# Packing the last 64 columns of the second expert weight into one stationary block: two passes instead of three

## The chip, the cores and the metric

The kernel runs on one core of one Trainium2 chip. The metric is the device time of one execution in microseconds (us); the median of 3 runs before the change is 893.87 us (893.85 to 896.25).

## What is computed

The program is a chain of three layers on 3072 tokens of width 320. Only the second and the third matter here:

```python
def _moe_ref(x, w_gate, w1, w2):          # x: 3072 x 320, 8 experts, 384 tokens each
    ...                                    # tokens are assigned to experts by descending logits
    for e in range(E):
        mask = assigned == e
        h = np.maximum(x[mask] @ w1[e], 0.0)     # w1[e]: 320 x 1024
        out[mask] = h @ w2[e]                    # w2[e]: 1024 x 320
def _moe2_ref(x, w_gate, w_val, w_out):
    gate = 1.0 / (1.0 + np.exp(-(x @ w_gate)))   # 320 x 1536
    val = x @ w_val
    return (gate * val @ w_out)                  # 1536 x 320
```

The first layer (an mLSTM attention) makes `x`. The assignment is sequential: which tokens an expert gets depends on the experts that were filled before it.

## The kernel before

**Two stages.** The attention comes first, then eight experts, one after the other (`expert(p, more)` exists once for each engine). Experts 1 to 5 are one hardware loop (`Fori(1, E - 2)`); expert 0 has the same body ahead of it, and 6 and 7 follow. A full body (`more is True`, experts 0 to 5) also chooses the tokens of a later expert, in small steps that are written by hand between the large matmuls. Expert 6 has only the end of that choice and expert 7 none.

**Numbers in two parts.** Matmuls take rounded fp32r operands. So weights and activations are each split into a high and a low part, and a product takes three passes: high by high, high weight by low activation, low weight by high activation. A stationary block is 128 x 128 of a weight; what moves is the activation, 128 x 384 tokens. ScalarE makes a high part by a copy, VectorE the low part by a subtraction from the same source.

**The second matmul of an expert (`ffn_out`, line 1239).** The 320 columns of w2 make three output blocks `j`: columns 0 to 127, 128 to 255, and a tail of 64. The tail is loaded twice by a second DMA (line 759), so that block 2 is 128 columns wide, with the 64 outputs standing on both halves of the partitions. Each block takes 8 contraction steps `k` by three passes, so 24 matmuls, and 72 in all. The result goes from PSUM `ps[j]` to `x2_hi[:, j]` (ScalarE, line 1057) and `x2_lo[:, j]` (VectorE, line 938). The doubling is used by the next layer: in `blocks` (line 1217) a contraction of 320 takes 3 + 3 passes for its two full parts (a = 0, 1) and 2 for the tail (a = 2), whose stationary block holds the high weights on partitions 0 to 63 and the low ones on 64 to 127. The order is a = 0, 1, 2; the first such block of an expert waits for the first two splits before its first pass and for the third one ahead of its seventh pass.

**The order of work around it.** TensorE's order within an expert is: `ffn_in` for m = 2 to 7, `ffn_out` for j = 0, 1, 2, then 12 rounds of gate block, value block and output rows (line 1262), then the first two `ffn_in` of the next expert. The choice of tokens is a binary-like descent of six levels n. In a full body level n does this around large block n (the blocks are numbered through; the three of `ffn_out` are n = 2, 3, 4):

```python
ffn_out(p, j, 0, M1 // 2)
mid(n)      # spread(r, n - 1): one matmul, L1182; waits for VectorE's count_full (L842)
ffn_out(p, j, M1 // 2, M1)
end(n)      # count(r, n): 24 small matmuls, L1176; waits for VectorE's thresholds (L835), in two halves
```

VectorE runs in strict order the counterpart: `early(n)` is `count_full(n - 1)` (line 842, which waits for the count of the level before), then comes `x2_part(p, j - 1)` (line 938, for the block that ended before), then `late(n)`: `descend(n - 1)` (lines 852 and 853, which wait for the spread) and `thresholds(n)` (lines 831 and 835). Dependent steps on VectorE are separated by a wait on a semaphore of its own.

**Weights.** w2 comes in pieces of 3, 3 and 2 row blocks into `raw` (double buffered), is split by ScalarE (line 722) and VectorE (line 732) during rounds 4 to 10 of the 12 of the expert before, and is complete well ahead of its `ffn_out`.

Of the kernel before, what the change touches and what calls it, by code (L numbers as in the profile page):

```python
# [6 lines left out]
F32 = mybir.dt.float32  # L7
F32R = mybir.dt.float32r
BF16 = mybir.dt.bfloat16
I32 = mybir.dt.int32  # L10
ALU = mybir.AluOpType
ACT = mybir.ActivationFunctionType
AX = mybir.AxisListType
P = 128


def need(eng, sem, value):

    if not (isinstance(value, int) and value <= 0):
        eng.wait_ge(sem, value)  # L20
# [528 lines left out]
def experts(nc, held, ctx, w1, w2, w_gate, w_val, w_out, x_dram, out, const, logits):  # L549
# [28 lines left out]
    def sb(name, shape, dt):  # L578
        return ctx.enter_context(nc.sbuf_tensor(name, shape, dt))
# [5 lines left out]
    def sem(name):  # L585
        return held.enter_context(nc.semaphore(name))


    Wgv = kept("Wgv", [P, 2, 5, F2], F32R)
    RAW = 3 * XW  # L590
    raw = kept("raw", [P, 2, RAW], F32)

    act8 = kept("act8", [P, NT, E], F32)
# [34 lines left out]
    idx_out = kept("idx_out", [P, TT], I32)  # L628
    Wo = sb("Wo", [P, M2, 2, DM], F32R)
    W1 = sb("W1", [P, 5, F1], F32R)  # L630
    W2 = sb("W2", [P, M1, 2, XW], F32R)

    x_hi = sb("x_hi", [P, 3, CAP], F32R)
    x_lo = sb("x_lo", [P, 3, CAP], F32R)
# [42 lines left out]
    EXPERT_PIECES = [("w1", a, 0, 0) for a in (2, 0, 1)] + [("w2", k0, min(3, M1 - k0), 0) for k0 in range(0, M1, 3)]  # L677

    def n_dmas(piece):
        return 2 if piece[0] == "w2" or (piece[0] == "w1" and piece[1] == 2) or (piece[0] == "gv" and piece[2] == 2) else 1  # L680

    n_shared, n_expert = len(SHARED_PIECES), len(EXPERT_PIECES)
    n_beside = 10
# [19 lines left out]
    def piece_views(piece, s):  # L703

        kind, a, b, c = piece
        if kind == "gv":
            cols = slice(c * HALF, (c + 1) * HALF)
            src = raw[:, s, 0:HALF]
            return (Wgv[:, a, 2 * b, cols], Wgv[:, a, 2 * b + 1, cols] if b < 2 else None, src)
        if kind == "out":  # L710
            src = raw[:, s, 0:3 * DM].rearrange("p (f n) -> p f n", f=3)
            return Wo[:, a:a + 3, 0, :], Wo[:, a:a + 3, 1, :], src
        if kind == "w1":
            return W1[:, 2 * a, :], W1[:, 2 * a + 1, :] if a < 2 else None, raw[:, s, 0:F1]
        src = raw[:, s, 0:b * XW].rearrange("p (k n) -> p k n", k=b)
        return W2[:, a:a + b, 0, :], W2[:, a:a + b, 1, :], src

    def split_hi(act, p, n):
        piece = (SHARED_PIECES if p is None else EXPERT_PIECES)[n]
# [4 lines left out]
    def split_lo(eng, p, n):  # L724
        piece = (SHARED_PIECES if p is None else EXPERT_PIECES)[n]
        eng.wait_ge(wt_hi, pieces_before(p, n) + 1)
        need(eng, wt_lo, pieces_before(p, n))
        hi, lo, src = piece_views(piece, n % 2)
        if lo is None:
# [7 lines left out]
    def load(sp, p, n, w1_row=None, w2_row=None):  # L737
        need(sp, wt_hi, pieces_before(p, n) - 1)
        need(sp, wt_lo, pieces_before(p, n) - 1)
        kind, a, b, c = (SHARED_PIECES if p is None else EXPERT_PIECES)[n]  # L740
        s = n % 2
        inc = raw_in[s]
        if kind in ("gv", "w1"):
            blk, width = (b, HALF) if kind == "gv" else (a, F1)
            for r0 in ((0, TAIL) if blk == 2 else (0,)):
                rows = TAIL if blk == 2 else P
                if kind == "gv":
                    src = (w_gate, w_val)[a][blk * P:blk * P + rows, c * HALF:(c + 1) * HALF]
                else:
                    src = w1_rows[bass.ds(w1_row + blk * P, rows), :]  # L750
                sp.dma_start(raw[r0:r0 + rows, s, 0:width], src).then_inc(inc, 16)
        elif kind == "out":
            sp.dma_start(raw[:, s, 0:3 * DM].rearrange("p (f n) -> p f n", f=3),
                         w_out[a * P:(a + 3) * P, :].rearrange("(f p) n -> p f n", p=P)).then_inc(inc, 16)
        else:
            dst = raw[:, s, 0:b * XW].rearrange("p (k n) -> p k n", k=b)
            src = w2_rows[bass.ds(w2_row + a * P, b * P), :].rearrange("(k p) n -> p k n", p=P)
            sp.dma_start(dst[:, :, 0:DM], src).then_inc(inc, 16)
            sp.dma_start(dst[:, :, DM:XW], src[:, :, DM - TAIL:DM]).then_inc(inc, 16)


    def sync(sp):
# [31 lines left out]
    def vector(dve, finished):  # L794
# [141 lines left out]
        def x2_part(p, j):  # L936
            dve.wait_ge(x2_hi_ready, 3 * p + j + 1)
            dve.tensor_tensor(x2_lo[:, j, :], ps[j][:, 0:CAP], x2_hi[:, j, :].bitcast(F32),  # L938
                              ALU.subtract).then_inc(x2_lo_ready, 1)
# [101 lines left out]
    def scalar(act, finished):  # L1041
# [12 lines left out]
        def x2_part(p, j):  # L1054
            act.wait_ge(f2_done, 3 * p + j + 1)
            need(act, v_done, M2 * p)
            act.activation(x2_hi[:, j, :], ps[j][:, 0:CAP], ACT.Copy).then_inc(x2_hi_ready, 1)

        def sigmoid(p, f):
            s = f % 2  # L1060
# [108 lines left out]
    def tensor(pe):  # L1169
# [38 lines left out]
        def blocks(out_ap, parts, cols, hi, lo, last_ready=None):  # L1208

            passes = []  # L1210
            for a in range(2):
                passes += [(2 * a, hi, a), (2 * a, lo, a), (2 * a + 1, hi, a)]
            passes += [(4, hi, 2), (4, lo, 2)]
            for k, (w, x, a) in enumerate(passes):
                if a == 2 and hi is x and last_ready is not None:
                    pe.wait_ge(*last_ready)
                ins = pe.matmul(out_ap, parts(w, cols), x[:, a, :], start=(k == 0), stop=(k == len(passes) - 1))  # L1217
            return ins

# [11 lines left out]
        def ffn_out(p, j, k0, k1):  # L1231
            cols = slice(j * P, (j + 1) * P)
            if k0 == 0:
                pe.wait_ge(wt_lo, n_shared + n_expert * (p + 1))
            for k in range(k0, k1):
                if k == 0 or k > j + 4:
                    pe.wait_ge(h_lo_ready, M1 * p + max(k, j + 4) + 1)
                for n, (w, x) in enumerate(((0, h_hi), (0, h_lo), (1, h_hi))):
                    ins = pe.matmul(ps[j][:, 0:CAP], W2[:, k, w, cols], x[:, k, :], start=(k == 0 and n == 0),  # L1239
                                    stop=(k == M1 - 1 and n == 2))  # L1240
# [25 lines left out]
        def expert(p, more):  # L1266
            r = p + 1

            def mid(n):
                if more:  # L1270
                    if more is True and 0 < n <= NPASS:
                        spread(r, n - 1)
                    if n == NPASS + 1:
                        ranks(r)

            def end(n):
                if more:
                    if more is True and n < NPASS:
                        count(r, n)
                    if n == NPASS + 3:  # L1280
                        compact(r)

            n = 0
            for m in range(2, M1):
                ffn_in(p, m)
                if m in (2, 5):
                    mid(n)
                if m in (4, 7):
                    end(n)
# [151 lines left out]
```

## Time and profile before

| what | value |
|---|---|
| median of 3 runs | 893.87 us |
| the profiled execution: its own time / its span | 893.91 / 892.1 us |
| TensorE busy with matmuls | 815.9 us, 91% of the span |
| VectorE busy | 531.5 us, 60% |
| ScalarE busy | 295.0 us, 33% |
| GpSimd busy | 132.5 us, 15% |
| DMA moved | 62.63 MB |

The span is the profiled execution from its first to its last instruction; the execution's own time is 1.8 us longer. A matmul's listed duration is that of one pipelined instruction (0.33 us for 384 columns), while the next one starts 0.17 us after it; so the starts tell the cost, not the durations. A row of the timeline gives the start in us, the length in us, the engine, the line, the operation, output and inputs, and how many instructions the row merges.

### The profile page before, as it was taken

To read this page: it belongs to the slowest core of one execution; us is meant where nothing else is said; L and a number is where in the kernel's file an instruction comes from. 1 tells how busy PE (TensorE), PEld (TensorE's weight loads), DVE (VectorE), ACT (ScalarE), POOL (GpSimd) and SP (SyncE) were. 2 spreads that over 40 slices of the span, in tenths; PEclk is the share of its full clock that TensorE was granted. 3 is DMA by queue.
4 is the path that set the end of the run, shared out by engine and by line. 5 is a ranking of instruction groups with operands and counts; after the bars stand their busy time and mean duration, and the time that the engine had idled before them with its cause. 6 is when DMAs were issued, how large, how long until landed. Compare 5 with 4: busy or idle time off the path is not lost.

```text
span 892.1 us, 17736 instructions
## 1 busy us (share of the span) xinstructions
PE 815.9 (91%) x6536; PEld 781.4 (88%) x6536; DVE 531.5 (60%) x1351; ACT 295.0 (33%) x554; POOL 132.5 (15%) x155
## 2 busy tenths in 40 slices
PE   3999999942499999999999999999999999999994
PEld 2999999931499999999999999999999999999994
DVE  6578787777757645764674576457656742652221
ACT  4345545420313421342143125213421432342221
POOL 4334333332100110101010101101010101101001
PEclk9999999975599999999999999999999999999998
DMA  6678778332401400320130014003201300230000
GB/s 114 130 147 170 167 151 170 86 98 72 141 1 49 121 23 2 102 68 22 47 103 18 22 47 121 22 0 97 71 22 47 103 18 23 82 88 23 1 1 22
DMA packets 135458, 62.63 MB, mean 70 GB/s; under 512 B 115120, under 2 KB 128688, under 8 KB 135408
## 3 DMA queue, kind: packets, MB, share of 16 engines
q1 hardware_dynamic: 132720, 53.31, 25.1%
q0 software_dynamic: 2688, 8.65, 2.7%
q8 instruction: 32, 0.52, 0.3%
q14 instruction: 18, 0.15, 0.0%
HBM read 52.90 MB, written 9.04 MB: 69 GB/s over the span
## 4 chain that ended last, share of the span: by engine, by line
PE 86%; DVE 9%; issue 2%; ACT 1%; DMA 1%; POOL 1%; ACTq 0%; DVEq 0%; SPq 0%; POOLq 0%
PE ps L1217 37%; PE psOut L1262 13%; PE ps L1239 12%; PE psI L465 5%; PE psR L1176 3%; PE psS L454 3%; PE psT L436 3%; PE psJ L471 2%; PE psX L497 2%; DVE shared L835 2%; PE psE L446 1%; PE psU L481 1%; PE psX L490 1%; PE psR L1205 1%; DVE theta L831 1%
## 5 line engine op out<-in xcount | busy, mean ns | idle before, releaser
L1217 PE MATMUL ps<-x_hi,Wgv 128*128 128x384 f32 x960 | 265.9, 341 | 0.2
L1217 PE MATMUL ps<-x_lo,Wgv 128*128 128x384 f32 x576 | 193.7, 336 | 0.0
L1217 PEld LDWEIGHTS ps<-x_hi,Wgv 128*128 128x128 f32 x960 | 175.2, 188 | 0.9 <-DVE x_lo L938 0.9
L1262 PE MATMUL psOut<-Wo,h_hi 128*128 128x320 f32 x576 | 127.8, 308 | 0.0
L1074 ACT ACTIVATE h_hi<-ps 128x384 fp32r<-128x384 f32 x96 | 47.2, 492 | 208.1 <-DVE ps L945 208.1
L1217 PEld LDWEIGHTS ps<-x_lo,Wgv 128*128 128x128 f32 x576 | 108.3, 188 | 0.0
L1239 PE MATMUL ps<-h_hi,W 128*128 128x384 f32 x384 | 105.1, 344 | 0.0
L1262 PEld LDWEIGHTS psOut<-Wo,h_hi 128*128 128x128 f32 x576 | 98.9, 188 | 0.0
L1217 PE MATMUL ps<-x_hi,W 128*128 128x384 f32 x320 | 89.9, 346 | 7.3 <-DVE h_lo L950 6.7
L1262 PE MATMUL psOut<-Wo,h_lo 128*128 128x320 f32 x288 | 88.9, 309 | 0.0
L945 DVE TENSOR_TENSOR ps<-prod,ps 128x384 f32<-128x384 f32 x96 | 53.6, 559 | 43.6 <-PE ps L1217 41.3
L950 DVE TENSOR_TENSOR h_lo<-ps,h_hi 128x384 fp32r<-128x384 f32 x96 | 53.3, 556 | 40.1 <-ACT h_hi L1074 40.1
L1138 POOL DMA_INDIRECT shared<-x_dram,idx x24 | 27.0, 1125 | 325.7 <-DVE idx L922 320.9
L1239 PEld LDWEIGHTS ps<-h_hi,W 128*128 128x128 f32 x384 | 70.4, 188 | 0.0
L1148 POOL DMA_INDIRECT out_dram<-y,idx_out x24 | 23.6, 983 | 300.1 <-ACT y L1079 295.2
L1217 PEld LDWEIGHTS ps<-x_hi,W 128*128 128x128 f32 x320 | 59.8, 191 | 9.2 <-DVE h_lo L950 6.8
L933 DVE SCALAR_TENSOR_TENSOR h_lo<-ps,h_hi 128x384 fp32r<-128x384 f32 x64 | 34.4, 554 | 53.8 <-ACT h_hi L1052 53.8
L1066 ACT ACTIVATE prod<-ps 128x384 f32<-128x384 f32 x96 | 47.2, 492 | 57.3 <-PE ps L1217 57.2
L732 DVE TENSOR_TENSOR W<-raw,W 128x1024 fp32r<-128x1024 f32 (+3 forms) x48 | 58.7, 1223 | 11.4 <-ACT W L722 9.0
L1217 PE MATMUL ps<-x_lo,W 128*128 128x384 f32 x192 | 65.4, 341 | 0.0
L1239 PE MATMUL ps<-h_lo,W 128*128 128x384 f32 x192 | 64.5, 336 | 0.0
L722 ACT ACTIVATE W<-raw 128x1024 fp32r<-128x1024 f32 (+2 forms) x48 | 50.6, 1055 | 23.2 <-DMA raw<-in_moe_w_dram 23.2
(181 smaller groups left out, 1247.0 us busy)
## 6 DMA issues: line engine op xcount, KB each, us to landing
raw<-in_moe_w_dram SPq DMA_DIRECT2D x16, 512.0 KB, 4.0
raw<-in_moe_w_dram SPq DMA_DIRECT2D x16, 480.0 KB, 3.7
raw<-in_moe_w_dram SPq DMA_DIRECT2D x16, 256.0 KB, 3.9
q_raw<-in_q_dram SPq DMA_DIRECT2D x24, 160.0 KB, 2.7
k_raw<-in_k_dram SPq DMA_DIRECT2D x24, 160.0 KB, 3.1
v_aug<-in_v_dram SPq DMA_DIRECT2D x24, 160.0 KB, 3.5
o_raw<-in_o_gate_dram SPq DMA_DIRECT2D x24, 160.0 KB, 3.5
x_dram<-x_sb SPq DMA_DIRECT2D x24, 160.0 KB, 2.0
```

The lines of the kernel that those rows point to most:

```text
L465: ins = pe.matmul(within[:, h, 0:DV], prob[:, h * P:(h + 1) * P], v_aug[:, j, h, :], start=True, stop=True)
L722: act.activation(hi, src, ACT.Copy).then_inc(wt_hi, 1)
L732: eng.tensor_tensor(lo, src, hi.bitcast(F32), ALU.subtract).then_inc(wt_lo, 1)
L933: dve.scalar_tensor_tensor(h_lo[:, m, :], ps[m % 4][:, 0:CAP], 0.0, h_hi[:, m, :].bitcast(F32), ALU.max, ALU.subtract).then_inc(h_lo_ready, 1)
L945: dve.tensor_tensor(ps[2 * s + 1][:, 0:CAP], prod[:, s, :], ps[2 * s + 1][:, 0:CAP], ALU.mult).then_inc(prod_ready, 1)
L950: dve.tensor_tensor(h_lo[:, s, :], ps[2 * (f % 2) + 1][:, 0:CAP], h_hi[:, s, :].bitcast(F32), ALU.subtract).then_inc(p_lo_ready, 1)
L1066: act.activation(prod[:, s, :], ps[2 * s][:, 0:CAP], ACT.Sigmoid).then_inc(sig_ready, 1)
L1074: act.activation(h_hi[:, PS + f % SLOTS, :], ps[2 * (f % 2) + 1][:, 0:CAP], ACT.Copy).then_inc(p_hi_ready, 1)
L1138: pool.indirect_dma_start(out=xg[:, t, :], out_offset=None, in_=x_dram, in_offset=bass.IndirectOffsetOnAxis(ap=idx[:, t:t + 1], axis=0)).t ...
L1217: ins = pe.matmul(out_ap, parts(w, cols), x[:, a, :], start=(k == 0), stop=(k == len(passes) - 1))
L1239: ins = pe.matmul(ps[j][:, 0:CAP], W2[:, k, w, cols], x[:, k, :], start=(k == 0 and n == 0), stop=(k == M1 - 1 and n == 2))
L1262: ins = pe.matmul(psOut[t][:, 0:DM], x[:, PS + s, cols], Wo[:, f, w, :], start=(f == 0 and n == 0), stop=(f == M2 - 1 and n == 2))
```

## The change

`ffn_out` takes three blocks q instead of j: q = 0 is now the tail, q = 1 and q = 2 are the two full blocks. The stationary block of the tail holds the 64 high columns beside the 64 low ones, so that two passes (moving high, moving low) do what three did; high and low results stand on partitions 0 to 63 and 64 to 127 of `ps[0]`. VectorE moves the lower half beside the upper one (through `prod`, which is free then) and adds them (`tail_sum`), ScalarE makes the high part of 64 partitions, VectorE copies it to the other 64 partitions, subtracts for the low part, and copies that one as well. The first gate block goes through its contraction in the order a = 0, 2, 1, as all gate and value blocks do. The tail of w2 is not loaded twice any more; its low part is written by a VectorE instruction of its own.

```diff
-    RAW = 3 * XW
+    RAW = max(3 * DM, F1)
-    W2 = sb("W2", [P, M1, 2, XW], F32R)
+    W2 = sb("W2", [P, M1, 2 * DM], F32R)
...
+        if piece[0] == "w2":
+            eng.tensor_tensor(lo[:, :, 0:TAIL], src[:, :, DM - TAIL:], hi[:, :, DM - TAIL:].bitcast(F32), ALU.subtract)
+            lo, src, hi = lo[:, :, TAIL:], src[:, :, 0:DM - TAIL], hi[:, :, 0:DM - TAIL]
...
-            sp.dma_start(dst[:, :, 0:DM], src).then_inc(inc, 16)
-            sp.dma_start(dst[:, :, DM:XW], src[:, :, DM - TAIL:DM]).then_inc(inc, 16)
+            sp.dma_start(dst, w2_rows[bass.ds(w2_row + a * P, b * P), :].rearrange("(k p) n -> p k n", p=P)).then_inc(inc, 16)
...
+        def tail_sum(p):
+            dve.wait_ge(f2_done, 3 * p + 1)
+            need(dve, prod_ready, M2 * p)
+            dve.tensor_copy(prod[0:TAIL, 0, :], ps[0][TAIL:P, 0:CAP]).then_inc(tail_moved, 1)
+            dve.wait_ge(tail_moved, p + 1)
+            dve.tensor_tensor(ps[0][0:TAIL, 0:CAP], ps[0][0:TAIL, 0:CAP], prod[0:TAIL, 0, :], ALU.add).then_inc(tail_summed, 1)
+        def x2_part(p, q):
+            if q == 0:
+                tail_sum(p)
+            dve.wait_ge(x2_hi_ready, 3 * p + q + 1)
+            if q == 0:
+                dve.tensor_copy(x2_hi[TAIL:P, 2, :], x2_hi[0:TAIL, 2, :].bitcast(F32))
+                dve.tensor_tensor(x2_lo[0:TAIL, 2, :], ps[0][0:TAIL, 0:CAP], x2_hi[0:TAIL, 2, :].bitcast(F32),
+                                  ALU.subtract).then_inc(tail_low, 1)
+                dve.wait_ge(tail_low, p + 1)
+                dve.tensor_copy(x2_lo[TAIL:P, 2, :], x2_lo[0:TAIL, 2, :].bitcast(F32)).then_inc(x2_lo_ready, 1)
+            else:
+                dve.tensor_tensor(x2_lo[:, q - 1, :], ps[q][:, 0:CAP], x2_hi[:, q - 1, :].bitcast(F32),
+                                  ALU.subtract).then_inc(x2_lo_ready, 1)
...
+            if q == 0:                                                   # ScalarE
+                act.wait_ge(tail_summed, p + 1)
+                act.activation(x2_hi[0:TAIL, 2, :], ps[0][0:TAIL, 0:CAP], ACT.Copy).then_inc(x2_hi_ready, 1)
...
+            if q == 0:                                                   # TensorE, ffn_out
+                passes = ((slice(2 * P, 3 * P), h_hi), (slice(2 * P, 3 * P), h_lo))
+            else:
+                cols, low = slice((q - 1) * P, q * P), slice(3 * P + (q - 1) * P, 3 * P + q * P)
+                passes = ((cols, h_hi), (cols, h_lo), (low, h_hi))
...
-                   (x2_lo_ready, 3 * p + 3) if f == 0 and g == 0 else None).then_inc((g_done, v_done)[g], 1)
+                   (x2_lo_ready, 3 * p + 3) if f == 0 and g == 0 else None, (0, 2, 1)).then_inc((g_done, v_done)[g], 1)
```

## Rows read from the trace of the kernel before

**Rows 1.** The page: engines' busy time, TensorE's granted clock in 40 slices.
```profile
PE 815.9 (91%) x6536; PEld 781.4 (88%) x6536; DVE 531.5 (60%) x1351; ACT 295.0 (33%) x554; POOL 132.5 (15%) x155
...
PEclk9999999975599999999999999999999999999998
```

**Rows 2.** The page: chain that ended last, shares of the span by line.
```profile
PE ps L1217 37%; PE psOut L1262 13%; PE ps L1239 12%; PE psI L465 5%; PE psR L1176 3%; PE psS L454 3%; PE psT L436 3%; PE psJ L471 2%; PE psX L497 2%; DVE shared L835 2%; PE psE L446 1%; PE psU L481 1%; PE psX L490 1%; PE psR L1205 1%; DVE theta L831 1%
```

**Rows 3.** Busy time by stretch: PE, PEld, DVE, ACT, POOL, clock, DMA share, GB/s.
```profile
417.00:438.00 21.00, 21.00 (x213) 19.43 (x210) 11.14 (x39) 2.89 (x8) 0.00 (x0) 1.00 0.00 0
```

**Rows 4.** Chain in order of time, experts 3, 4, 6: start, length, what.
```profile
489.36 4.19 PE ps L1217 x24
...
571.36 4.19 PE ps L1217 x24
...
743.70 12.50 PE ps L1239 x72
```

**Rows 5.** Timeline of TensorE, ffn_out and first gate block of expert 2.
```profile
417.26 0.42 PE L1239 MATMUL ps<-h_hi,W 128*128 128x384 f32 x1
...
419.46 0.18 PE L1182 MATMUL psR<-ident_bf,n_full 128*128 128x8 bf16 x1
...
421.70 0.77 PE L1176 MATMUL psR<-shared,pref 128*128 128x31 bf16 x24
422.32 0.42 PE L1239 MATMUL ps<-h_hi,W 128*128 128x384 f32 x1
...
426.73 0.77 PE L1176 MATMUL psR<-shared,pref 128*128 128x31 bf16 x24
...
432.37 0.42 PE L1217 MATMUL ps<-x_hi,Wgv 128*128 128x384 f32 x1
...
433.32 0.51 PE L1217 MATMUL ps<-x_hi,Wgv 128*128 128x384 f32 x2
```

**Rows 6.** Timeline of VectorE, the same stretch.
```profile
418.23 0.08 DVE L842 DVE_READ_ACCUMULATOR full<-psR 128x1 bf16 x1
419.68 0.17 DVE L852 TENSOR_REDUCE digit<-psR 128x1 int32<-128x8 f32 x1 [1.37 <-PE psR L1182]
...
420.41 1.00 DVE L835 TENSOR_TENSOR shared<-best,theta 128x372 bf16<-128x372 f32 x2
422.50 0.19 DVE L842 TENSOR_SCALAR_CACHE_REDUCE full<-psR 128x31 bf16<-128x31 f32 x1 [1.09 <-PE psR L1176]
...
422.62 0.55 DVE L938 TENSOR_TENSOR x_lo<-ps,x_hi 128x384 fp32r<-128x384 f32 x1
...
432.48 0.56 DVE L938 TENSOR_TENSOR x_lo<-ps,x_hi 128x384 fp32r<-128x384 f32 x1 [0.99 <-ACT x_hi L1057]
```

**Rows 7.** Timeline of ScalarE, the same stretch.
```profile
431.95 0.49 ACT L1057 ACTIVATE x_hi<-ps 128x384 fp32r<-128x384 f32 x1 [4.54 <-PE ps L1239]
```

**Rows 8.** Groups of VectorE by line and shape: count, busy us, mean ns.
```profile
L276 DVE COPY num<-psI 128x328 f32<-128x328 f32 x4 | 2.0, 499 | 7.2 <-PE psI L465 7.2
...
L920 DVE COPY id_parts<-psR 128x6 f32<-128x6 f32 x8 | 1.3, 157 | 0.6 <-PE psR L1194 0.6
```

**Rows 9.** Timeline of VectorE: back-to-back subtractions; one-source operation on 63 and 31 columns.
```profile
414.62 0.32 DVE L831 TENSOR_SCALAR theta<-thr_tab,base,to_float 128x63 int32<-128x63 int32 x1
...
416.69 1.48 DVE L933 SCALAR_TENSOR_TENSOR h_lo<-ps,h_hi 128x384 fp32r<-128x384 f32 x3
...
420.08 0.30 DVE L831 TENSOR_SCALAR theta<-thr_tab,base,to_float 128x31 int32<-128x31 int32 x1
```

**Rows 10.** Timeline of VectorE, then of TensorE, first gate block of expert 6.
```profile
756.75 0.56 DVE L938 TENSOR_TENSOR x_lo<-ps,x_hi 128x384 fp32r<-128x384 f32 x1 [3.60 <-ACT x_hi L1057]
...
757.64 0.34 PE L1217 MATMUL ps<-x_lo,Wgv 128*128 128x384 f32 x1
```

**Rows 11.** Groups of VectorE by shape: splits of w1 and w2.
```profile
L732 DVE TENSOR_TENSOR W<-raw,W 128x1152 fp32r<-128x1152 f32 x16 | 21.7, 1354 | 2.1 <-DVE base L821 1.0 <-ACT W L722 1.0
...
L732 DVE TENSOR_TENSOR W<-raw,W 64x1024 fp32r<-64x1024 f32 x8 | 9.8, 1223 | 1.3 <-ACT W L722 1.1
```

More of the change, by code:

```diff
@@ L664, in experts @@
     h_done, h_hi_ready, h_lo_ready = sem("h_done"), sem("h_hi_ready"), sem("h_lo_ready")
+    tail_moved, tail_summed, tail_low = sem("tail_moved"), sem("tail_summed"), sem("tail_low")
     f2_done, x2_hi_ready, x2_lo_ready = sem("f2_done"), sem("x2_hi_ready"), sem("x2_lo_ready")
@@ L679, in n_dmas @@
     def n_dmas(piece):
-        return 2 if piece[0] == "w2" or (piece[0] == "w1" and piece[1] == 2) or (piece[0] == "gv" and piece[2] == 2) else 1
+        return 2 if (piece[0] == "w1" and piece[1] == 2) or (piece[0] == "gv" and piece[2] == 2) else 1
     n_shared, n_expert = len(SHARED_PIECES), len(EXPERT_PIECES)
@@ L714, in piece_views @@
             return W1[:, 2 * a, :], W1[:, 2 * a + 1, :] if a < 2 else None, raw[:, s, 0:F1]
-        src = raw[:, s, 0:b * XW].rearrange("p (k n) -> p k n", k=b)
-        return W2[:, a:a + b, 0, :], W2[:, a:a + b, 1, :], src
+        src = raw[:, s, 0:b * DM].rearrange("p (k n) -> p k n", k=b)
+        return W2[:, a:a + b, 0:DM], W2[:, a:a + b, DM:], src
     def split_hi(act, p, n):
@@ L728, in split_lo @@
         hi, lo, src = piece_views(piece, n % 2)
-        if lo is None:
+        if piece[0] == "w2":
+            eng.tensor_tensor(lo[:, :, 0:TAIL], src[:, :, DM - TAIL:], hi[:, :, DM - TAIL:].bitcast(F32), ALU.subtract)
+            lo, src, hi = lo[:, :, TAIL:], src[:, :, 0:DM - TAIL], hi[:, :, 0:DM - TAIL]
+        elif lo is None:
             hi, src = hi[TAIL:P], src[TAIL:P]
@@ L755, in load @@
         else:
-            dst = raw[:, s, 0:b * XW].rearrange("p (k n) -> p k n", k=b)
-            src = w2_rows[bass.ds(w2_row + a * P, b * P), :].rearrange("(k p) n -> p k n", p=P)
-            sp.dma_start(dst[:, :, 0:DM], src).then_inc(inc, 16)
-            sp.dma_start(dst[:, :, DM:XW], src[:, :, DM - TAIL:DM]).then_inc(inc, 16)
+            dst = raw[:, s, 0:b * DM].rearrange("p (k n) -> p k n", k=b)
+            sp.dma_start(dst, w2_rows[bass.ds(w2_row + a * P, b * P), :].rearrange("(k p) n -> p k n", p=P)).then_inc(inc, 16)
     def sync(sp):
@@ L934, in h_part @@
                                      ALU.subtract).then_inc(h_lo_ready, 1)
[L936 to L939, printed above, removed]
+        def tail_sum(p):
[17 more added lines that the diff above has]
+                                  ALU.subtract).then_inc(x2_lo_ready, 1)
         def product(p, f):
@@ L1052, in h_part, with x2_part @@
             act.activation(h_hi[:, m, :], ps[m % 4][:, 0:CAP], ACT.Relu).then_inc(h_hi_ready, 1)
-        def x2_part(p, j):
-            act.wait_ge(f2_done, 3 * p + j + 1)
+        def x2_part(p, q):
             need(act, v_done, M2 * p)
-            act.activation(x2_hi[:, j, :], ps[j][:, 0:CAP], ACT.Copy).then_inc(x2_hi_ready, 1)
+            if q == 0:
+                act.wait_ge(tail_summed, p + 1)
+                act.activation(x2_hi[0:TAIL, 2, :], ps[0][0:TAIL, 0:CAP], ACT.Copy).then_inc(x2_hi_ready, 1)
+            else:
+                act.wait_ge(f2_done, 3 * p + q + 1)
+                act.activation(x2_hi[:, q - 1, :], ps[q][:, 0:CAP], ACT.Copy).then_inc(x2_hi_ready, 1)
         def sigmoid(p, f):
@@ L1206, in turn_x, with blocks @@
             ins.then_inc(xt_done, 1)
[L1208 to L1213, printed above, removed]
+        def blocks(out_ap, parts, cols, hi, lo, last_ready=None, order=(0, 1, 2)):
+            passes, waited = [], last_ready is None
+            for a in order:
+                passes += [(4, hi, 2), (4, lo, 2)] if a == 2 else [(2 * a, hi, a), (2 * a, lo, a), (2 * a + 1, hi, a)]
             for k, (w, x, a) in enumerate(passes):
-                if a == 2 and hi is x and last_ready is not None:
+                if a == order[2] and not waited:
                     pe.wait_ge(*last_ready)
+                    waited = True
                 ins = pe.matmul(out_ap, parts(w, cols), x[:, a, :], start=(k == 0), stop=(k == len(passes) - 1))
@@ L1229, in ffn_in, with ffn_out @@
                    (x_lo_ready, 3 * p + 3) if m == 0 else None).then_inc(h_done, 1)
-        def ffn_out(p, j, k0, k1):
-            cols = slice(j * P, (j + 1) * P)
+        def ffn_out(p, q, k0, k1):
+            if q == 0:
+                passes = ((slice(2 * P, 3 * P), h_hi), (slice(2 * P, 3 * P), h_lo))
+            else:
+                cols, low = slice((q - 1) * P, q * P), slice(3 * P + (q - 1) * P, 3 * P + q * P)
+                passes = ((cols, h_hi), (cols, h_lo), (low, h_hi))
             if k0 == 0:
@@ L1235, in ffn_out @@
             for k in range(k0, k1):
[L1236 to L1240, printed above, removed]
+                if k == 0 or k > q + 4:
+                    pe.wait_ge(h_lo_ready, M1 * p + max(k, q + 4) + 1)
+                for n, (cols, x) in enumerate(passes):
+                    ins = pe.matmul(ps[q][:, 0:CAP], W2[:, k, cols], x[:, k, :], start=(k == 0 and n == 0),
+                                    stop=(k == M1 - 1 and n == len(passes) - 1))
             if k1 == M1:
@@ L1290, in expert @@
                     n += 1
-            for j in range(3):
-                ffn_out(p, j, 0, M1 // 2)
+            for q in range(3):
+                ffn_out(p, q, 0, M1 // 2)
                 mid(n)
-                ffn_out(p, j, M1 // 2, M1)
+                ffn_out(p, q, M1 // 2, M1)
                 end(n)
```

## The prediction

> **What bounds the kernel now.** The first view is the page's busy time: TensorE's matmuls fill 91% of the span, the next engine 60%, and the granted clock stands at its upper level (2.4 GHz) for all but the slices where the first stage hands over to the second [rows 1]. The second is the chain that ended last: TensorE's lines head it, and the line that the change shortens, L1239, is 12% of it, about 107 us; VectorE's thresholds L835 are on it with 2% [rows 2]. The third is the busy time of the stretch in which an expert with token choice runs `ffn_out`: TensorE has no idle time there (21.00 of 21.00 us) and VectorE is at half, at clock 1.00 [rows 3]. So a matmul taken out there is worth its whole spacing, until VectorE comes late. The chain in order of time gives the spacing: 72 matmuls of `ffn_out` in 12.50 us, 0.1736 us each [rows 4]. The last view is the timeline of the three engines in that stretch; it shows who just makes it in time.
>
> **What is removed.** Eight of 72 matmuls per expert: 8 x 0.1736 = 1.39 us, and for eight experts 11.1 us. All of it is on the path.
>
> **What is added on TensorE.** The first gate block now waits for the last split ahead of its sixth pass, no longer its seventh.
> - Experts 6 and 7 do wait there. The split ended at 757.31 and the held seventh pass started at 757.47 (one spacing before 757.64) [rows 10]: 0.16 us from a VectorE end to the matmul; I use 0.15. The release comes at the same time after the last block, with one more pass behind it: 0.17 us lost in each of the two.
> - Experts 0 to 5 have a count (24 small matmuls) ahead of the gate block. The sixth pass starts at 433.32, the split ends at 433.04 and can release TensorE at 433.19 [rows 5, 6]: 0.13 us to spare, cost nothing. If the split came over 0.13 us later against TensorE, it would cost that excess.
>
> **Block q = 0 in a full expert.** It shortens the cover of the token choice. Before, the block starts at 417.26, the spread comes at 419.46, `digit` follows 0.22 later at 419.68, and the count starts at 421.70, 2.24 us after the spread [rows 5, 6]. Each half of the block loses four matmuls, 0.69 us.
> - Spread: at 418.77. What it waits for was there at 418.31 [rows 6]: no wait.
> - `digit` at 418.99. The thresholds start 0.73 later, and two halves take 1.00 (420.41 less 419.68 and the length of that row [rows 6]): the first ends 1.27 (two operations overlap by some 0.08, so one is 0.54) and the second 1.73 us after `digit`, at 420.26 and 420.72; TensorE can go at 420.41 and 420.87.
> - The count would start at 420.32 and reach its second half 0.31 later (it takes 0.62 [rows 5]). So it waits 0.09 and 0.15: **0.24 us**. q = 1 starts at 421.18 instead of 422.32.
>
> **Block q = 1 in a full expert.** Here stands the new work, between `count_full` and `digit`; VectorE executes in order, so `digit`, the thresholds and, behind them, TensorE's count are queued behind it. VectorE's subtraction ended here at 423.17, and the matching `digit` came a spacing of block to spread (2.20) and 0.22 after 422.32, at 424.74 [rows 5, 6]: 1.57 us of idle time, and that is the cover.
> - `count_full` 0.18 after the block starts, the next instruction 0.12 later (422.50, 422.62 [rows 6]): the move from PSUM starts at 421.48. A PSUM copy of 328 columns takes 0.499 us [rows 8]; the subtraction of 384, from PSUM as well, 0.55 to 0.56 [rows 6], so a copy of 384 takes 0.56. It ends at 422.04.
> - 0.04 for a wait on an own semaphore or from ScalarE (431.95 + 0.49 to 432.48 [rows 6, 7]). The addition, like the subtraction of the same form, 0.56: 422.08 to 422.64. ScalarE's copy 0.49 [rows 7]: 422.68 to 423.17. VectorE goes on at 423.21. TensorE's q = 1 does not care, since it writes another bank; but VectorE stands still meanwhile.
> - Copy of the high part from SBUF to SBUF, subtraction 0.56, 0.04, copy of the low part. The trace has no such copy. Upper end: one column a cycle like a subtraction, three of which take 1.48, so 0.46 from start to start [rows 9]. Lower end: the 0.16 of a 6-column copy [rows 8]. The nearest row in kind, one source in SBUF, takes 0.32 for 63 columns and 0.30 for 31 [rows 9], 0.6 ns a column; on top of the 6-column copy's 0.16 that is 0.39 for 384, and a follower starts some 0.09 before the end (0.55 less 0.46). I take 0.30. Subtraction 423.51 to 424.07, second copy 424.11, `digit` at 424.41.
> - Unhindered, `digit` would stand at 421.18 + 2.20 + 0.22 = 423.60; it is 0.81 late. The second thresholds release TensorE at 424.41 + 1.73 + 0.15 = 426.29; the count starts at 421.18 + 4.41 = 425.59 and wants its second half at 425.90. Lost: **0.39 us**.
>
> VectorE's fp32 copies from SBUF to SBUF can run at two columns a cycle, with a fixed part of 58 cycles at 0.96 GHz, says the Trainium skill ("VectorE: DVE Perf Modes", the modes and the cycle table). By that a copy would take an estimated 0.26 us instead of my 0.39, and the whole would come out some 1.5 us lower, within my range. The slope of [rows 9] speaks for it, on few columns.
>
> **Block q = 2** starts about 0.75 us earlier than before, with VectorE's work as it was (two subtractions' order unchanged), so nothing more is lost.
>
> **Loading of w2.** One DMA less per piece; ScalarE's copy is a sixth narrower; VectorE's split of 1152 columns (1.35 us [rows 11]) becomes one of 192 and one of 768, so 192 columns less and one instruction more. This lies beside TensorE's rounds, well ahead of `ffn_out`: nothing. If it did get later, the gate rounds would have to wait for `product`, behind the split.
>
> **Sum.** A full expert gains 1.39 - 0.24 - 0.39 = 0.76, six give 4.6; the last two give 1.39 - 0.17 = 1.22 each, 2.4. Together 7.0 us from the profiled execution's 893.91: **886.9 us**. The median of the runs shown, 893.87, is the same to 0.04.
>
> **Bounds.** Both SBUF copies at 0.46: `digit` 0.32 later, gain 0.44 a full expert, total 5.0, 888.9 us. Both at 0.16: 0.28 earlier, gain 1.04, total 8.7, 885.2 us.
>
> **Rivals.**
> - *Slow copies* (20%): the upper end, 888.9 us. For it: no row of an SBUF copy, and the next wide VectorE rows go at a column a cycle. Against it: the slope of [rows 9].
> - *All hidden* (9%): the count does not wait, as its release is faster than I read or the thresholds need only part of what I gave them. 11.1 less 0.35: 883.1 us. Against it: 0.24 at q = 0 follows from rows alone, and the thresholds are already on the chain [rows 2].
> - *No change* (5%): 0.7 us more in VectorE's sequence at q = 1 eats the full experts' gain, 2.4 us of the last two remain, 891.5 us; or the removed passes come back elsewhere. Against it: TensorE has no idle time that could be moved [rows 3].
> - *Slower* (3%): the three copies that cross from one half of the partitions to the other cost two cycles a column. The PSUM one takes 0.40 more and each SBUF one 0.60, 1.6 us in all before `digit`. Then a full expert loses 0.84, six lose 5.0, less the 2.4 of the last two: 896.5 us. It decides once the sequence is 1.16 us longer than my sum. For it: no row moves data between partitions on VectorE. Against it: nothing in the trace prices a start on another partition; a split of 64 partitions, on the upper half of both sides, costs what one of 128 does: 1.22 us for 1024 columns on 64 partitions, 1.35 for 1152 on 128 [rows 11], 1 ns a column apart.
>
> **Chances.** My forecast has 63%. A measurement of this kernel can tell 0.3% (2.7 us) from no change, so 891.2 is the border: faster takes the forecast, slow copies and all hidden, 92%; same 5%; slower 3%. Range: from just above all hidden to past slow copies with some 0.1 us more per full expert, 883.5 to 889.5; about 17% is left out.
>
> **What would show it.** L1239 has 512 matmuls. Expert 7's `ffn_out` takes 64 x 0.1736 = 11.1 us. In full experts q = 0 to q = 1 takes 3.9 us instead of 5.06, q = 1 to q = 2 5.4 instead of 5.02; `digit` of q = 1 stands right behind the second copy, without idle time; the waits list L1176 behind L835 with 0.6 us per full expert; the period of the loop falls from 82.00 [rows 4] to 81.24 us. The prediction is wrong if that wait is missing or above 1.2 us, if the first gate block of a full expert waits too, or if the period does not fall.

## The result, and the profile after

The changed kernel takes 887.62 us (median of 5 runs, 886.07 to 889.63), the kernel before 893.87 us (5 runs beside it, 892.54 to 896.25). The ratio is 0.9924, 95% interval 0.9907 to 0.9941, so by the ratio some 6.8 us less, between 5.3 and 8.3 (6.3 by the two medians). The prediction was 886.9 us, within 883.5 to 889.5.

The profiled execution took 889.63 us with a span of 887.8 us, only 4.3 us under the profiled execution of before. Its first `ffn_out` began at 255.3 us instead of 253.2: the attention stage ahead of the experts was 2.1 us longer there. That part scatters from run to run (below), so the experts' part is compared by itself: from the first `ffn_out` to the end 632.5 us, before 638.9. That is 6.4 us.

The page of the changed kernel, engines and chain by line, against [rows 1, 2]:

```profile
PE 809.0 (91%) x6472; PEld 772.4 (87%) x6472; DVE 544.4 (61%) x1407; ACT 291.5 (33%) x554; POOL 133.1 (15%) x155
...
PE ps L1243 37%; PE psOut L1293 13%; PE ps L1270 8%; PE psI L465 4%; PE psR L1202 4%; PE psS L454 3%; PE psT L436 3%; PE psX L497 2%; PE psJ L471 2%; DVE shared L839 2%; PE psE L446 1%; PE psU L481 1%; PE psX L490 1%; DVE theta L835 1%; PE psR L1231 1%
```

TensorE issues 64 matmuls less. Its `ffn_out` (L1270, before L1239) falls from 12% to 8% of the chain, which is more than the passes removed: at one place of each full expert the chain now runs over VectorE instead. What TensorE waits for in the experts' part (a view of all waits from 262 us on: us in total, times, longest), first before, then after; L1202 is the count's matmul, before L1176:

```profile
PE ps L1217 <- DVE h_lo L950: 6.7, 6, 1.2
...
PE ps L1243 <- DVE h_lo L972: 6.3, 6, 1.1
PE psR L1202 <- DVE shared L839: 1.7, 6, 0.3
PE ps L1243 <- DVE x_lo L960: 0.7, 2, 0.3
```

The wait of the count for the thresholds is new, once in each of six full experts. The list gives 0.28 us each. It counts from the listed end of the matmul in front (0.34 us long), so it misses the time up to there and what the count loses inside itself; the starts below give the whole.

The chain in order of time, against [rows 4] (loop period, and the bare `ffn_out` of expert 6):

```profile
489.33 4.19 PE ps L1243 x24
...
570.66 4.19 PE ps L1243 x24
...
741.66 11.11 PE ps L1270 x64
```

The period is 81.33 us, before 82.00; 64 matmuls take 11.11 us, 0.1736 each as before. The timeline of TensorE in expert 2 shows what the three blocks take, against [rows 5]:

```profile
417.91 0.42 PE L1270 MATMUL ps<-h_hi,W 128*128 128x384 f32 x1
...
419.42 0.18 PE L1208 MATMUL psR<-ident_bf,n_full 128*128 128x8 bf16 x1
...
420.97 0.92 PE L1202 MATMUL psR<-shared,pref 128*128 128x31 bf16 x24
421.74 0.43 PE L1270 MATMUL ps<-h_hi,W 128*128 128x384 f32 x1
...
423.92 0.18 PE L1208 MATMUL psR<-ident_bf,n_full 128*128 128x8 bf16 x1
...
426.60 0.92 PE L1202 MATMUL psR<-shared,pref 128*128 128x31 bf16 x24 [0.28 <-DVE shared L839]
427.37 0.43 PE L1270 MATMUL ps<-h_hi,W 128*128 128x384 f32 x1
...
432.40 0.42 PE L1243 MATMUL ps<-x_hi,Wgv 128*128 128x384 f32 x1
```

Block q = 0 takes 3.83 us (before 5.06), q = 1 5.63 us (before 5.02), q = 2 5.03 us as before. A count takes 0.92 us on the row, where it took 0.77: the rows fit a count that stands with its first half done and waits for the second half of the thresholds. So 1.39 us went, and 0.16 and 0.61 us came back. VectorE at q = 1, against [rows 6]:

```profile
421.93 0.19 DVE L846 TENSOR_SCALAR_CACHE_REDUCE full<-psR 128x31 bf16<-128x31 f32 x1 [0.56 <-PE psR L1202]
422.05 0.09 DVE L846 DVE_READ_ACCUMULATOR full<-psR 128x1 bf16 x1
422.16 0.56 DVE L944 COPY prod<-ps 64x384 f32<-64x384 f32 x1
422.75 0.56 DVE L946 TENSOR_TENSOR ps<-ps,prod 64x384 f32<-64x384 f32 x1
423.92 0.35 DVE L954 CAST x_hi<-x_hi 64x384 fp32r<-64x384 f32 x1 [0.61 <-ACT x_hi L1080]
424.29 0.55 DVE L955 TENSOR_TENSOR x_lo<-ps,x_hi 64x384 fp32r<-64x384 f32 x1
424.88 0.35 DVE L958 CAST x_lo<-x_lo 64x384 fp32r<-64x384 f32 x1
425.26 0.17 DVE L856 TENSOR_REDUCE digit<-psR 128x1 int32<-128x8 f32 x1
```

`digit` (L856) has no idle time in front of it any more. It stands at 425.26, 1.12 us after the 424.14 at which the spread (423.92 plus 0.22) would have let it start. The only idle time in the sequence is 0.61 us for ScalarE's copy.

### The profile page after: what moved, and what is told of

The parts are those of the page before. It is cut to its first block, busy times and chain, and to the rows that moved or that the text cites. A ratio compares the mean times of both kernels' runs of the same rounds, so it can differ in the third digit from the quotient of the medians.

```text
span 887.8 us, 17584 instructions
## 1 busy us (share of the span) xinstructions
PE 809.0 (91%) x6472; PEld 772.4 (87%) x6472; DVE 544.4 (61%) x1407; ACT 291.5 (33%) x554; POOL 133.1 (15%) x155
## 4 chain that ended last, share of the span: by engine, by line
PE 82%; DVE 12%; issue 3%; ACT 1%; DMA 1%; POOL 1%; DVEq 0%; ACTq 0%; SPq 0%; POOLq 0%
PE ps L1243 37%; PE psOut L1293 13%; PE ps L1270 8%; PE psI L465 4%; PE psR L1202 4%; PE psS L454 3%; PE psT L436 3%; PE psX L497 2%; PE psJ L471 2%; DVE shared L839 2%; PE psE L446 1%; PE psU L481 1%; PE psX L490 1%; DVE theta L835 1%; PE psR L1231 1%
## 5 line engine op out<-in xcount | busy, mean ns | idle before, releaser
L1243 PE MATMUL ps<-x_hi,Wgv 128*128 128x384 f32 x960 | 281.1, 342 | 0.7 <-DVE x_lo L960 0.7
L1270 PE MATMUL ps<-h_hi,W 128*128 128x384 f32 x320 | 93.0, 346 | 0.0
L1270 PE MATMUL ps<-h_lo,W 128*128 128x384 f32 x192 | 64.5, 336 | 0.0
L1270 PEld LDWEIGHTS ps<-h_hi,W 128*128 128x128 f32 x320 | 59.0, 189 | 0.0
L1202 PEld LDWEIGHTS psR<-shared,pref 128*128 128x128 bf16 x1008 | 32.1, 99 | 30.2 <-issue 20.1
L1202 PE MATMUL psR<-shared,pref 128*128 128x31 bf16 (+2 forms) x1008 | 38.3, 186 | 21.0 <-DVE shared L839 21.0
```

The costliest lines, as they stand in the source:

```text
L1202: ins = pe.matmul(psR[:, LEVELS[n]], pref_cols[:, t * E:t * E + P], above[:, t, LEVELS[n]], start=(t == 0), stop=(t == NT - 1))
L1270: ins = pe.matmul(ps[q][:, 0:CAP], W2[:, k, cols], x[:, k, :], start=(k == 0 and n == 0), stop=(k == M1 - 1 and n == len(passes) - 1))
```

## The experiments

Two theories are told apart. **A**: what came back is the time that VectorE's new sequence at q = 1 and the shorter q = 0 make TensorE's counts wait. **B**: it came back since the shorter block pulls the token choice together, whatever VectorE does at q = 1. The lengths below are from each kernel's profile (expert 2 for the blocks, the mean over four loop rounds for the period); the ratio is to the kernel before, run on the same chip.

| kernel | q = 0 | q = 1 | q = 2 | period | median us (runs) | ratio, 95% |
|---|---|---|---|---|---|---|
| before | 5.06 | 5.02 | 5.03 | 82.00 | 893.87 (5) | |
| changed | 3.83 | 5.63 | 5.03 | 81.32 | 887.62 (5) | 0.9924, 0.9907 to 0.9941 |
| changed, again | 3.83 | 5.63 | 5.05 | 81.35 | 887.44 (5) | 0.9919, 0.9905 to 0.9933 |
| copies behind the thresholds | 3.83 | 5.05 | 5.03 | 80.72 | 884.93 (4) | 0.9885, 0.9868 to 0.9901 |
| no sum, no copies | 3.83 | 5.05 | 5.02 | 80.75 | 884.19 (4) | 0.9872, 0.9854 to 0.9890 |
| third pass kept | 5.06 | 5.61 | 5.04 | 82.54 | 897.56 (11) | 1.0039, 1.0024 to 1.0053 |
| one more copy | 3.83 | 5.89 | 5.05 | 81.63 | 889.54 (5) | 0.9941, 0.9928 to 0.9955 |
| copies on ScalarE | 3.83 | 5.03 | 5.03 | 80.67 | 883.95 (4) | 0.9878, 0.9863 to 0.9894 |
| copies read as fp32r | 3.83 | 5.63 | 5.03 | 81.31 | 887.01 (6) | 0.9921, 0.9905 to 0.9937 |
| ScalarE, spread after 3 steps | 3.66 | 5.03 | 5.02 | 80.53 | 883.45 (6) | 0.9877, 0.9858 to 0.9897 |
| one more copy, to the other half | 3.83 | 5.89 | 5.04 | 81.56 | 891.05 (6) | 0.9958, 0.9943 to 0.9974 |

**The same kernel again.** No edit.

> The changed kernel once more, beside the others on one chip. Both theories: the median 887.6 us, 6.3 below the kernel before, and in the experts' part the same intervals as in its first profile: q = 0 to q = 1 3.83 us, q = 1 to q = 2 5.63, loop period 81.33 us. If the first stage (up to the first ffn_out) was 2.1 us later than before by chance, its length will scatter here and in the runs beside it; if the change lengthens it, it will be about 2 us later in every kernel with the change.

Median, blocks and period came again. The first `ffn_out` began at 251.6 us, 3.7 us earlier than in the first profile of the same kernel. In the other kernels below it lay between 252.4 and 255.1. So the length of the first stage is scatter, and a single profile's span can't judge a change of this size; the period of the loop can.

**The copies behind the thresholds.**

```diff
-            if q == 0:
-                tail_sum(p)
...
                 early(n)
-                if j > 0:
-                    x2_part(p, j - 1)
+                if j == 1:
+                    tail_sum(p)
+                if j == 2:
+                    x2_part(p, 1)
                 late(n)
+                if j == 1:
+                    x2_part(p, 0)
```

> tail_sum stays where it is, but the two copies and the subtraction of the tail move behind descend and thresholds on VectorE. Theory A (the sequence between count_full and digit at q = 1 makes TensorE's count wait): tail_sum ends 0.8 us before the spread is there, so digit comes 0.22 after the spread as before the change, q = 1 to q = 2 takes 5.02 us again, the period falls by 0.56 to 0.6 us to 80.75, and the time by 3.5 us to about 884.1. Theory B (the count waits since the shorter q = 0 pulled the whole token choice together, whatever stands on VectorE at q = 1): the wait of 0.6 us stays, period 81.3, 887.6 us.

VectorE in expert 2 of this kernel:

```profile
421.24 0.56 DVE L946 TENSOR_TENSOR ps<-ps,prod 64x384 f32<-64x384 f32 x1
422.64 0.17 DVE L856 TENSOR_REDUCE digit<-psR 128x1 int32<-128x8 f32 x1 [0.84 <-PE psR L1210]
...
424.40 0.35 DVE L952 CAST x_hi<-x_hi 64x384 fp32r<-64x384 f32 x1
```

`digit` waits for the spread again (0.84 us idle), the copies follow the thresholds, and q = 1 takes 5.05 us. The work is the same, only its place is another, and 0.58 us of the 0.61 are gone. Theory B falls. The period fell by 0.60 us and the median by 2.5 us against the changed kernel beside it (887.44), less than the 3.5 expected but with both scattering by a us or more.

**Passes alone.** The tail is split as the other blocks are; the sum of the halves and the copies are left out.

```diff
-            if q == 0:
-                tail_sum(p)
...
+                dve.tensor_tensor(x2_lo[:, 2, :], ps[0][:, 0:CAP], x2_hi[:, 2, :].bitcast(F32),
+                                  ALU.subtract).then_inc(x2_lo_ready, 1)
...
-                act.wait_ge(tail_summed, p + 1)
-                act.activation(x2_hi[0:TAIL, 2, :], ps[0][0:TAIL, 0:CAP], ACT.Copy).then_inc(x2_hi_ready, 1)
+                act.wait_ge(f2_done, 3 * p + 1)
+                act.activation(x2_hi[:, 2, :], ps[0][:, 0:CAP], ACT.Copy).then_inc(x2_hi_ready, 1)
```

> Leaves out the sum of the two halves and both copies: the tail is split over all 128 partitions by one ScalarE copy and one VectorE subtraction, as before the change, with the two passes kept. So it prices the removed passes alone. Theory A: 1.39 us less per expert, less 0.16 of wait at the count of q = 0 in six experts and less 0.23 in the gate block of the last two: period 80.77 us, 9.7 us in all, about 884.1 us. Theory B: q = 1 to q = 2 stays at 5.6 us and the time near 887.6.

Period 80.75 and 884.19 us: the same as with the copies behind the thresholds. So with the right place the whole sequence on VectorE costs TensorE nothing.

**The new work alone.** A third pass for the tail again.

```diff
-                passes = ((slice(2 * P, 3 * P), h_hi), (slice(2 * P, 3 * P), h_lo))
+                passes = ((slice(2 * P, 3 * P), h_hi), (slice(2 * P, 3 * P), h_lo), (slice(2 * P, 3 * P), h_hi))
```

> The tail gets a third pass again (high by high once more, so that its sum is not the reference's), all new work on VectorE stays. It prices that work alone. Theory A: q = 0 takes 5.06 us again, q = 1 to q = 2 stays at 5.6, period 82.6 us, and the last two experts pay 0.23 us each: about 4.1 us slower than the kernel before, 898 us. Theory B: with the cover of q = 0 back the wait at q = 1 goes too, period 82.0, 894.3 us.

TensorE in expert 2 of this kernel:

```profile
421.81 0.77 PE L1202 MATMUL psR<-shared,pref 128*128 128x31 bf16 x24
422.43 0.42 PE L1270 MATMUL ps<-h_hi,W 128*128 128x384 f32 x1
...
427.27 0.92 PE L1202 MATMUL psR<-shared,pref 128*128 128x31 bf16 x24 [0.28 <-DVE shared L839]
428.04 0.43 PE L1270 MATMUL ps<-h_hi,W 128*128 128x384 f32 x1
```

The count behind q = 0 takes its 0.77 us again, as there is cover, and the one behind q = 1 waits as before. Without the saved passes the change loses 3.5 us (0.39% by the ratio, 0.24 to 0.53%). Both halves of theory A are seen apart: the 0.16 us belongs to the shorter block, the 0.6 us to VectorE's sequence.

**One more copy.**

```diff
                 dve.tensor_copy(x2_hi[TAIL:P, 2, :], x2_hi[0:TAIL, 2, :].bitcast(F32))
+                dve.tensor_copy(prod[0:TAIL, 1, :], x2_hi[0:TAIL, 2, :].bitcast(F32))
```

> One more SBUF copy of 64 x 384 directly behind the first (into a tile that is free then). Theory A: every 0.1 us of this sequence costs TensorE 0.1 us in six experts: the copy takes 0.35 us and its follower starts 0.37 after it, digit comes 0.37 later, q = 1 to q = 2 takes 6.0 us, period 81.7, 2.2 us more in all, about 889.8 us. Theory B: no change, 887.6 us.

VectorE in expert 2 of this kernel:

```profile
422.40 0.35 DVE L954 CAST x_hi<-x_hi 64x384 fp32r<-64x384 f32 x1 [0.61 <-ACT x_hi L1081]
422.77 0.35 DVE L955 COPY prod<-x_hi 64x384 f32<-64x384 f32 x1
423.04 0.54 DVE L956 TENSOR_TENSOR x_lo<-ps,x_hi 64x384 fp32r<-64x384 f32 x1
```

The added copy lasts 0.35 us, but its follower starts 0.27 us after it, and q = 1 grew by 0.26: what is put into the sequence is paid one for one. The size was expected as 0.37, and that miss led to the two experiments on copies below.

**The copies on ScalarE.**

```diff
-                dve.tensor_copy(x2_hi[TAIL:P, 2, :], x2_hi[0:TAIL, 2, :].bitcast(F32))
...
-                dve.wait_ge(tail_low, p + 1)
-                dve.tensor_copy(x2_lo[TAIL:P, 2, :], x2_lo[0:TAIL, 2, :].bitcast(F32)).then_inc(x2_lo_ready, 1)
...
+                act.wait_ge(x2_hi_ready, 3 * p + 1)
+                act.activation(x2_hi[TAIL:P, 2, :], x2_hi[0:TAIL, 2, :].bitcast(F32), ACT.Copy)
+                act.wait_ge(tail_low, p + 1)
+                act.activation(x2_lo[TAIL:P, 2, :], x2_lo[0:TAIL, 2, :].bitcast(F32), ACT.Copy).then_inc(x2_lo_ready, 1)
```

> The two SBUF copies go to ScalarE, which is idle here; tail_sum and the subtraction stay on VectorE ahead of descend. Theory A: digit comes 0.75 us earlier, so 0.37 late instead of 1.12; the count bears about 0.5 late without waiting (1.12 less the 0.61 lost), so it does not wait: q = 1 to q = 2 5.02 us, period 80.75, about 884.1 us, the same as with the copies behind the thresholds. Rival C (ScalarE's copies are slow or hold back the copy of q = 1 and with it VectorE): the wait stays at over 0.3 us, above 885.9 us.

ScalarE, then VectorE, in expert 2 of this kernel:

```profile
419.76 0.48 ACT L1077 ACTIVATE x_hi<-ps 64x384 fp32r<-64x384 f32 x1 [5.43 <-DVE ps L946]
420.28 0.53 ACT L1079 ACTIVATE x_hi<-x_hi 64x384 fp32r<-64x384 f32 x1
420.87 0.52 ACT L1081 ACTIVATE x_lo<-x_lo 64x384 fp32r<-64x384 f32 x1
...
420.28 0.55 DVE L954 TENSOR_TENSOR x_lo<-ps,x_hi 64x384 fp32r<-64x384 f32 x1 [0.61 <-ACT x_hi L1077]
420.76 0.15 DVE L856 TENSOR_REDUCE digit<-psR 128x1 int32<-128x8 f32 x1
```

A copy is slower there (0.52 against 0.35 us), but it stands beside VectorE's work, on an engine that is idle here. `digit` comes right behind the subtraction, some 0.26 us late, and the count does not wait: the slack is there, as theory A has it.

**Copies that read fp32r.**

```diff
-                dve.tensor_copy(x2_hi[TAIL:P, 2, :], x2_hi[0:TAIL, 2, :].bitcast(F32))
+                dve.tensor_copy(x2_hi[TAIL:P, 2, :], x2_hi[0:TAIL, 2, :])
...
-                dve.tensor_copy(x2_lo[TAIL:P, 2, :], x2_lo[0:TAIL, 2, :].bitcast(F32)).then_inc(x2_lo_ready, 1)
+                dve.tensor_copy(x2_lo[TAIL:P, 2, :], x2_lo[0:TAIL, 2, :]).then_inc(x2_lo_ready, 1)
```

> The two SBUF copies read their source as fp32r instead of fp32, so that VectorE need not convert. In the trace a converting copy of 64 x 384 held its follower for 0.37 us, a plain one (fp32 to fp32) for 0.27. Theory A1 (the conversion is what keeps the follower back): digit comes 0.2 us earlier, q = 1 to q = 2 takes 5.43 us, period 81.13, about 886.4 us. Theory A2 (the follower waits since it reads what the copy wrote, or because of the move to other partitions): 0.37 stays, 5.63 us, 887.6 us.

VectorE in expert 2 of this kernel:

```profile
421.43 0.36 DVE L954 CAST x_hi<-x_hi 64x384 fp32r<-64x384 f32 x1 [0.61 <-ACT x_hi L1080]
421.80 0.55 DVE L955 TENSOR_TENSOR x_lo<-ps,x_hi 64x384 fp32r<-64x384 f32 x1
```

Inconclusive: the trace shows the instruction as a CAST from f32 all the same, with its follower 0.37 us after it. It tests neither A1 nor A2.

**A copy to the other half.**

```diff
                 dve.tensor_copy(x2_hi[TAIL:P, 2, :], x2_hi[0:TAIL, 2, :].bitcast(F32))
+                dve.tensor_copy(prod[TAIL:P, 1, :], x2_hi[0:TAIL, 2, :].bitcast(F32))
```

> The kernel with one more SBUF copy, this time fp32 to fp32 but into the other 64 partitions. It tells what makes the follower of the two copies start only after their end. If it is the move to other partitions, the follower starts 0.37 us after this copy; if it is the conversion to fp32r (the added copy within the same partitions held its follower for 0.27), 0.27 us. The period is 81.6 (0.27) or 81.7 us (0.37); the total tells no difference, the timeline does.

VectorE in expert 2 of this kernel:

```profile
424.19 0.35 DVE L954 CAST x_hi<-x_hi 64x384 fp32r<-64x384 f32 x1 [0.61 <-ACT x_hi L1081]
424.47 0.35 DVE L955 COPY prod<-x_hi 64x384 f32<-64x384 f32 x1
424.83 0.55 DVE L956 TENSOR_TENSOR x_lo<-ps,x_hi 64x384 fp32r<-64x384 f32 x1
```

The follower of the plain copy into the other half starts after 0.36 us, so conversion is not what holds it. The converting copy itself, which held its follower for 0.36 or 0.37 us in every other kernel that has it, now holds it for 0.28: its follower goes from half to half as well. The period, 81.56 us, fits; the median, 891.05 us, is 1.5 us above that of the kernel with the copy in the same half (run on another chip; the ratios are 0.9958 and 0.9941), which the loop does not explain and which I leave open (the first `ffn_out` of its profile began at 255.1 us).

**The spread after three steps.** On top of the copies on ScalarE.

```diff
-                ffn_out(p, q, 0, M1 // 2)
+                cut = 3 if q == 0 else M1 // 2
+                ffn_out(p, q, 0, cut)
                 mid(n)
-                ffn_out(p, q, M1 // 2, M1)
+                ffn_out(p, q, cut, M1)
```

> Copies on ScalarE, and the spread comes after three of the eight steps of block q = 0 instead of four. It tests the other term, the 0.16 us that the count behind q = 0 waits since that block got shorter. Theory A: VectorE gets the spread 0.35 us earlier (it had what it needs 0.47 before), the thresholds are ready when the count comes, q = 0 to q = 1 takes 3.67 instead of 3.83 us, period 80.5, about 0.9 us below the kernel with the copies on ScalarE, 883.0 us. Rival: q = 0 to q = 1 stays 3.83, as the spread now waits for count_full itself.

TensorE in expert 2 of this kernel:

```profile
416.18 0.42 PE L1271 MATMUL ps<-h_hi,W 128*128 128x384 f32 x1
...
417.34 0.18 PE L1209 MATMUL psR<-ident_bf,n_full 128*128 128x8 bf16 x1
...
419.23 0.77 PE L1203 MATMUL psR<-shared,pref 128*128 128x31 bf16 x24
419.84 0.42 PE L1271 MATMUL ps<-h_hi,W 128*128 128x384 f32 x1
```

The count takes 0.77 us again and the block 3.66 us. The period fell by 0.14 us against the copies on ScalarE alone. The medians (883.95 and 883.45) and the ratios (0.9878 and 0.9877) of the two can't be told apart, so this step is shown by the timeline only. With that the full experts pay for no wait of this change, and 883.45 us is the lowest of all kernels tried: some 4 us under the changed kernel, 10.6 us by the medians (894.0 beside it; ratio 0.9877) under the one before.

## Why the prediction was right, and where a term was off

- **The removed passes** are worth 0.1736 us each and 1.39 us per expert: 12.50 us became 11.11 in expert 6, and the kernel without the sum gives them back.
- **The release of TensorE** was put 0.15 us after the end of what VectorE does, and this was a wrong reading of [rows 10]: it took the matmul behind the held one as one spacing (0.17 us) away. The chain in order of time of the kernel before has the held pass of expert 6 at 757.36, only 0.05 us after the split's end at 757.31, and 0.28 us ahead of the next one (757.64). The changed kernel has the same two distances (753.93, 753.98, 754.26; its rows stand below).

```profile
757.36 6.16 PE ps L1217 x34
```

The counts agree. At q = 0 the thresholds end at 421.37 (420.37 and 1.00) and the count's second half takes 0.31, and q = 1 starts at 421.74: so the release came 0.06 after their end.

```profile
420.37 1.00 DVE L839 TENSOR_TENSOR shared<-best,theta 128x372 bf16<-128x372 f32 x2
```

- **The wait behind q = 0** was put at 0.24 us and is 0.16. The place was right, and the kernel with the earlier spread removes just this. The 0.09 for the first half is missing: with the release at 0.06 the count starts on time, and only the 0.15 of its second half is left.
- **The wait behind q = 1** was put at 0.39 us and is 0.61. This is the term that was mis-sized. `digit` was forecast 0.81 us late and is 1.12. That is 0.31 more, and the earlier release takes 0.09 off: 0.39 + 0.31 - 0.09 is the 0.61 measured. So two wrong terms worked against each other, and part of the closeness of the total is luck. ScalarE's copy (0.48), the move (0.56), the addition (0.56) and the subtraction (0.55) took what the rows had said; the missing 0.3 us lies at the seams, between the end of one instruction and the start of the next. The move started 0.11 us after the start of the row before it, not together with it; ScalarE started 0.10 after the addition instead of 0.04; and the followers of the two copies came after 0.37 and 0.38 us where I took 0.30 each.
- **The price of an SBUF copy** was 0.35 us for 384 columns. I worked out 0.39 from a slope over 32 columns, put on top of the 0.16 us of a 6-column copy. That copy reads PSUM (`psR`), and the rows of the slope themselves start from some 0.28 us, so 0.39 came near by luck. The prediction says that the trace has no SBUF copy; it has one, ahead of the experts, of 192 columns in 0.251 us:

```profile
L788 DVE COPY act<-e_rank 128x192 f32<-128x192 f32 x1 | 0.3, 251 | 0.0
```

From it to the 0.354 us of 384 columns is 0.54 ns a column, about half of the 1 ns that a subtraction takes [rows 11], so two columns a cycle where that takes one. This agrees with the mode that the Trainium skill names ("VectorE: DVE Perf Modes", the modes). The fixed part of 58 cycles in the Trainium skill's table there (the TRN2 errata) would give an estimated 0.26 us, and the trace does not agree. The Trainium skill says in the same section that the fixed part was measured nearer 150 cycles; that gives an estimated 0.36 for 384 columns and 0.26 for 192, and the trace agrees with both.
- **The first gate block** costs a full expert nothing: its first pass starts at 432.40, 5.03 us after q = 2 as before, and the passes follow each other without a gap. In the last two experts it costs 0.23 us, where I had 0.17. The further 0.06 us is a later release: ScalarE's copy starts 0.43 us after the start of the block's last matmul (752.42, 752.85), where it took 0.37 before (755.85, 756.22), and the split follows it. Why it is later stays open.

```profile
753.37 0.56 DVE L960 TENSOR_TENSOR x_lo<-ps,x_hi 128x384 fp32r<-128x384 f32 x1 [3.60 <-ACT x_hi L1083]
...
753.98 0.44 PE L1243 MATMUL ps<-x_hi,Wgv 128*128 128x384 f32 x1 [0.35 <-DVE x_lo L960]
754.26 0.34 PE L1243 MATMUL ps<-x_lo,Wgv 128*128 128x384 f32 x1
```

(VectorE, then TensorE, expert 6 of the changed kernel.) Expert 6 gained 1.08 us and expert 7 1.2, where 1.22 each was forecast; 0.07 us of expert 6 went in its later rounds.

- **The sum.** A full expert gained 0.68 us (forecast 0.76): 0.62 in `ffn_out`, and 0.06 after it, which I had not counted. It lies ahead of the next expert's `ffn_in`: TensorE's wait for `h_lo` there is 1.11 us before and 1.04 after (6.7 and 6.3 us for six in the list above). Why stays open. Six times 0.68, 1.08 and 1.2 are 6.4 us, as the trace shows from the first `ffn_out` on, and the forecast was 7.0.
- **The rivals.** *All hidden* (883.1 us) was not this kernel, but it is what the changed order of work reaches (883.5 to 884.9 us). *Slow copies* (0.46 us from start to start) did not come, but half of its time did: the followers came after 0.37 and 0.38 us, where the forecast had 0.30. The length of the copies, 0.35 us, is not the cause; the missing overlap is. *Slower* asked for copies that cost twice as much when they cross the partitions; a crossing copy lasts 0.35 us like one that stays.

## What to carry to other kernels

Price a removed matmul by the distance of starts, and then read, for each engine that executes in order, what stands behind the new work and who waits for that: here a sequence of 3.1 us (422.16 to 425.26) stood where the old one and its idle time made 2.1, and the most loaded engine paid for part of the rest although nobody waited for the new result yet. A result that is needed late belongs behind the work whose result is needed early; moving three instructions, or giving two of them to an idle engine, was worth almost as much as the waits had cost. A shortened block also shortens the cover of every small step interleaved with it.

## What the runs showed that I had not expected

VectorE starts an instruction 0.07 to 0.09 us before its predecessor's row ends, but not always. In the rows above the overlap is missing whenever an input or the output starts on another partition than that of the instruction before (0 or 64 here). "Shifted" is a copy from partitions 0 to 63 into 64 to 127. Shifted copy, then subtraction in place, 0.37 us; copy in the same half, then subtraction, 0.27; shifted copy, then shifted copy, 0.28; shifted copy, then `digit`, 0.38 (all copies 0.35 us long). The subtraction on 64 partitions followed by `digit` on 128 overlaps (0.48 of 0.55 us). The move reads the upper half behind a row that starts on partition 0, and it too starts only at that row's end (0.11 us after its start at 422.05). The copy to the other half was run to tell this from conversion.

These pairs alone would also fit another reading: that a change of the shift between source and destination costs the overlap. The trace of the kernel before speaks against it. Its attention stage fills a table by two copies without any shift, first from partitions 0 to 63 into the same ones, then from 64 to 127 into the same ones (line 254):

```profile
17.91 0.33 DVE L249 COPY W_ST<-psS 128x192 f32<-128x192 f32 x1
18.17 0.24 DVE L254 COPY BETA<-psJ 64x96 f32<-64x96 f32 x1
18.43 0.26 DVE L254 COPY BETA<-psJ 64x96 f32<-64x96 f32 x1
```

The first of them starts 0.07 us before the row in front ends, the second only 0.02 us after the first has ended. So a change of the first partition is enough. No run was made for this alone, and why the engine does so stays open.
